# Routing tail: tables of the early tokens ahead of the late ranks, and identity turns in two gaps of TensorE

### Which function is being tuned?

```python
def _attn_ref(q, k, v):                       # q, k, v: 4 x 8 x 576 x 64
    scores = scale * np.matmul(q, k.transpose(0, 1, 3, 2))
    kth = np.partition(scores, -32, axis=-1)[..., -32:-31]
    scores = np.where(scores >= kth, scores, -1e9)
    attn = softmax(scores)                    # written out in the original
    return np.matmul(attn, v)

def _moe_ref(x, w_a, w_b, w_out):             # x: 2304 x 512, d_ff 1536
    return (x @ w_a) * (x @ w_b) @ w_out

def _moe2_ref(x, w_gate, w1, w2):             # 8 experts, 512 -> 1024 -> 512
    logits = x @ w_gate
    expert_idx = np.argmax(logits, axis=1)
    gate_w = softmax(logits)[np.arange(N), expert_idx]
    for e in range(E):
        mask = expert_idx == e
        out[mask] = gate_w[mask, None] * (np.maximum(x[mask] @ w1[e], 0.0) @ w2[e])
    return out
```

### Which lines change?

VectorE computes where each expert's tiles start, and then the slots and tables of the 17 early columns, before it takes up the ranks of the 3 late ones. The token products wait for the early table at column 0 and for the late one at column 17, where they waited at columns 0 and 10. The gate tables are made in two steps over all 20 columns instead of four over ten. TensorE does 16 transposes of the identity into the bank `sB` behind the last late row turn, and 20 more between the token products and the gate products; nothing reads what they write, and they wait for nothing.

```diff
--- before.py
+++ after.py
@@ -113,7 +113,7 @@
     KF1 = F1 // P
     MT = N // P + E - 1
     MTP = MT + MT % 2
-    R_GROUP = RT // 2
+    IN_GAP = (16, 20)
     assert D == 64 and H * D == DM and 2 * REST == P and MAIN == 4 and PAIRS == 4
 
     PLAN = dense_plan(SLOTS, KF, KD, SIZES, POSTS, A_FROM)
@@ -972,24 +972,28 @@
 
             dve.wait_ge(ranks_done, 1)
             ranks = tB[:, 0:(LATE + 1) * E].rearrange("p (t e) -> p t e", e=E)
-            step(dve.tensor_tensor(picked[:, late, :], ranks[:, 0:LATE, :], onehot[:, late, :], ALU.mult))
-            rows_within(late)
             step(dve.tensor_scalar(rounded[:, :], ranks[:, LATE, :], 0.5 * P - 0.5, TO_128, ALU.add, ALU.add))
             step(dve.tensor_scalar(filled[:, 1:1 + E], rounded[:, :], TO_128, float(P), ALU.subtract, ALU.max))
             step(dve.tensor_tensor_scan(tile_start[:, :], ones[:, 0:E], filled[:, 0:E], 0.0, ALU.mult, ALU.add))
-            step(dve.tensor_tensor(picked[:, :, :], onehot[:, :, :], across(tile_start[:, :], RT), ALU.mult))
-            step(dve.tensor_reduce(slot128[:, :], picked[:, :, :], AX.X, ALU.add))
-            step(dve.tensor_tensor(slot128[:, :], slot128[:, :], floor128[:, :], ALU.add))
-
-            def over_tiles(ap):
-                return ap.unsqueeze(2).broadcast_to([TP, R_GROUP, MTP])
-
-            for r in range(0, RT, R_GROUP):
-                g = slice(r, r + R_GROUP)
-                step(dve.tensor_tensor(is_tile[:, g, :], place128[:, :].unsqueeze(1).broadcast_to([TP, R_GROUP, MTP]),
-                                       over_tiles(slot128[:, g]), ALU.is_equal))
-                step(dve.tensor_tensor(of_token[:, g, :], is_tile[:, g, :], over_tiles(token[:, g]), ALU.mult))
+
+            def over_tiles(ap, n):
+                return ap.unsqueeze(2).broadcast_to([TP, n, MTP])
+
+            def place_tokens(t):
+
+                n = t.stop - t.start
+                step(dve.tensor_tensor(picked[:, t, :], onehot[:, t, :], across(tile_start[:, :], n), ALU.mult))
+                step(dve.tensor_reduce(slot128[:, t], picked[:, t, :], AX.X, ALU.add))
+                step(dve.tensor_tensor(slot128[:, t], slot128[:, t], floor128[:, t], ALU.add))
+                step(dve.tensor_tensor(is_tile[:, t, :], place128[:, :].unsqueeze(1).broadcast_to([TP, n, MTP]),
+                                       over_tiles(slot128[:, t], n), ALU.is_equal))
+                step(dve.tensor_tensor(of_token[:, t, :], is_tile[:, t, :], over_tiles(token[:, t], n), ALU.mult))
                 dve.sem_inc(of_token_ready, 1)
+
+            place_tokens(early)
+            step(dve.tensor_tensor(picked[:, late, :], ranks[:, 0:LATE, :], onehot[:, late, :], ALU.mult))
+            rows_within(late)
+            place_tokens(late)
 
 
             dve.wait_ge(exp_ready, 1)
@@ -1002,11 +1006,8 @@
             dve.sem_inc(row_ready, 1)
 
             step(dve.tensor_tensor(gate_lo[:, :], gate[:, :], gate_hi[:, :].bitcast(F32), ALU.subtract))
-            for r in range(0, RT, R_GROUP):
-                g = slice(r, r + R_GROUP)
-                for half, part_of in enumerate((gate_hi[:, :].bitcast(F32), gate_lo[:, :])):
-                    step(dve.tensor_tensor(of_gate[:, g, half, :], is_tile[:, g, :], over_tiles(part_of[:, g]),
-                                           ALU.mult))
+            for half, part_of in enumerate((gate_hi[:, :].bitcast(F32), gate_lo[:, :])):
+                step(dve.tensor_tensor(of_gate[:, :, half, :], is_tile[:, :, :], over_tiles(part_of[:, :], RT), ALU.mult))
             dve.sem_inc(of_gate_ready, 1)
 
             step(dve.tensor_tensor_scan(tile_end[:, :], ones[:, 0:E], filled[:, 1:1 + E], 0.0, ALU.mult, ALU.add))
@@ -1488,15 +1489,23 @@
             late_rank(LATE, 1, ones[AT_TAIL, :], onehot[AT_TAIL, RT - 1:RT, :], False, True).then_inc(ranks_done, 1)
             late_turn(2)
 
+            def keep_turning(times):
+
+                for _ in range(times):
+                    pe.transpose(sB[:, 0, 0:P], ident[:, :], ident[:, :])
+
+            keep_turning(IN_GAP[0])
+
             def valid(r):
                 return AT_TAIL if r % sum(POSTS) == sum(POSTS) - 1 else slice(0, P)
 
             for r in range(RT):
-                if r % R_GROUP == 0:
-                    pe.wait_ge(of_token_ready, r // R_GROUP + 1)
+                if r in (0, EARLY):
+                    pe.wait_ge(of_token_ready, 1 if r < EARLY else 2)
                 ins = pe.matmul(tB[:, 512:512 + MTP], is_row[valid(r), r, :], of_token[valid(r), r, :],
                                 start=r == 0, stop=r == RT - 1)
             ins.then_inc(tokens_done, 1)
+            keep_turning(IN_GAP[1])
             pe.wait_ge(of_gate_ready, 1)
             for r in range(RT):
                 ins = pe.matmul(tB[:, 0:2 * MTP], is_row[valid(r), r, :],
```

### What did one profiled run look like?

One profiled execution on the slowest core, in us unless ns is written; L12 is line 12 of the kernel. 1 busy time (PEld: TensorE's weight loads), 2 busy tenths in 40 slices (PEclk: granted clock), 3 DMA queues, 4 the chain that ended last, 5 costly groups with the idle time before them and its releaser, 6 DMA issues.

```text
span 1264.7 us, 23792 instructions
## 1 busy us (share of the span) xinstructions
PE 1179.8 (93%) x8132; PEld 1049.2 (83%) x8132; DVE 909.6 (72%) x1997; ACT 746.7 (59%) x1579; POOL 678.8 (54%) x714
## 2 busy tenths in 40 slices
PE   4666899999999999999999999999979999998998
PEld 3555789999799899889999979999767888887886
DVE  7999999999899998998999989500661553334500
ACT  5877777776788777778776667622014343433342
POOL 3766766544556545455554444422115776676833
PEclk9877899999999999999999999999969999998999
DMA  5221212311331320231131131051335135554100
GB/s 135 79 79 50 74 24 58 104 33 25 79 91 29 99 62 26 55 92 43 48 100 32 25 90 53 5 192 59 118 111 184 66 129 180 177 178 162 39 10 12
DMA packets 151284, 101.44 MB, mean 80 GB/s; under 512 B 81597, under 2 KB 130749, under 8 KB 151168
## 3 DMA queue, kind: packets, MB, share of 16 engines
q1 hardware_dynamic: 143664, 83.71, 22.8%
q0 software_dynamic: 4000, 11.28, 2.5%
q10 hardware_dynamic: 3504, 4.93, 1.1%
HBM read 90.46 MB, written 11.27 MB: 80 GB/s over the span
## 4 chain that ended last, share of the span: by engine, by line
PE 84%; DVE 12%; issue 1%; ACT 1%; POOL 0%; DMA 0%; POOLq 0%; SPq 0%; DVEq 0%; ACTq 0%
PE mB L1295 23%; PE mB L1308 15%; PE sB L1519 7%; PE mB L1519 7%; PE oB L1372 6%; PE sB L1347 6%; PE tB L1407 5%; DVE top L850 5%; DVE work L862 4%; PE mB L1524 3%; PE sB L1524 3%; PE tB L1559 2%; PE oB L1392 1%; PE mB L1318 1%; PE tB L1249 1%
## 5 line engine op out<-in xcount | busy, mean ns | idle before, releaser
L850 DVE MAX8 top<-work 128x8 f32<-128x576 f32 x432 | 304.2, 746 | 0.0
L662 POOL TENSOR_TENSOR score<-score,under 128x576 f32<-128x576 f32 x144 | 185.3, 1287 | 155.1 <-ACT under L1124 152.7
L1295 PE MATMUL mB<-x_hi,w_hi 128*128 128x256 f32 (+1 forms) x768 | 235.9, 307 | 4.7 <-POOL x_lo L703 2.4
L1295 PE MATMUL mB<-x_lo,w_hi 128*128 128x256 f32 (+1 forms) x768 | 228.4, 297 | 0.0
L1295 PE MATMUL mB<-x_hi,w_lo 128*128 128x256 f32 (+1 forms) x768 | 228.3, 297 | 0.0
L862 DVE MATCH_REPLACE8 work<-top,work 128x576 f32<-128x576 f32 x288 | 211.8, 743 | 0.0
L1308 PE MATMUL mB<-hT,wo 128*128 128x256 f32 (+1 forms) x768 | 195.2, 406 | 0.0
L1308 PEld LDWEIGHTS mB<-hT,wo 128*128 128x128 f32 x768 | 142.0, 190 | 35.1
L895 DVE CAST e_hi<-e_raw 128x4096 fp32r<-128x4096 f32 x16 | 48.1, 3004 | 161.3 <-SPq L635 115.8
L1295 PEld LDWEIGHTS mB<-x_hi,w_hi 128*128 128x128 f32 x768 | 146.9, 191 | 5.2 <-issue 2.6
L1295 PEld LDWEIGHTS mB<-x_lo,w_hi 128*128 128x128 f32 x768 | 147.1, 192 | 0.0
(11 more groups left out here) (179 smaller groups left out, 2415.7 us busy)
## 6 DMA issues: line engine op xcount, KB each, us to landing
e_raw<-in_moe_w_dram SPq DMA_DIRECT2D x16, 2048.0 KB, 12.2
wo<-in_moe_w_out_dram SPq DMA_DIRECT2D x32, 768.0 KB, 4.8
vsb<-in_v_dram SPq DMA_DIRECT2D x64, 128.0 KB, 2.5
qraw<-in_q_dram SPq DMA_DIRECT2D x63, 64.0 KB, 2.1
kraw<-in_k_dram SPq DMA_DIRECT2D x31, 128.0 KB, 2.5
rows_dram<-yrow ACTq DMA_DIRECT2D x15, 256.0 KB, 2.0
hT<-in_moe_w_a_dram SPq DMA_DIRECT2D x12, 256.0 KB, 3.1
hT<-in_moe_w_b_dram SPq DMA_DIRECT2D x12, 256.0 KB, 2.9
```

Of the source, the lines that this page charges most:

```text
L662: pool.tensor_tensor(score[:, m % RING, 0:S], score[:, m % RING, 0:S], under[:, :], ALU.subtract).then_inc(masked, 1)
L850: ins = dve.max(best8, src)
L1295: ins = pe.matmul(bank[:, 0:size], ww[:, w, kk, at], x[:, kk, 0:size], start=n == 0, stop=n == 3 * KD - 1)
```

### What were the times without the change?

| what | value |
|---|---|
| median of 3 runs | 1262.09 us (1261.81 to 1264.53) |
| the profiled execution | 1266.61 us, its span 1264.7 us |
| mean granted clock over the span | 0.965 |
| TensorE / VectorE busy, share of the span | 93% / 72% |
| granted clock, 919 to 921 / 921 to 923 us | 1.00 / 0.99 |
| granted clock, 923 to 926 us | 0.50 |
| granted clock, 944 to 946 / 947 to 949 us | 0.50 / 1.00 |
| first idle of TensorE in the tail | 3.65 us, ended by `of_token_ready` |
| second idle of TensorE in the tail | 2.60 us, ended by `of_gate_ready` |
| later idle of TensorE for an expert's weights | 3.4 us, once |

### What did the forecast say?

Everything behind the routing tail's chain of waits was taken as bound by TensorE, so the tail's saving reaches the end. 1.3 + 0.4 - 2.2 + 2.6 + 2.7 = about 5 us, giving 1257 us, range 1252.5 to 1261.8.

### Faster or slower?

The kernel needs nearly the same time, 0.25% less.

| | kernel before | changed kernel |
|---|---|---|
| median, 20 runs each, run together | 1264.57 us (1261.6 to 1266.96) | 1261.39 us (1258.44 to 1264.31) |
| ratio to before, with 95% interval | | 0.9975 [0.9967, 0.9983] |
| the profiled execution | 1266.61 us, span 1264.7 | 1260.39 us, span 1258.5 |
| mean granted clock | 0.965 | 0.971 |

The change gains 0.25%, 3.2 us by the medians. The base matters: the three runs shown ahead of the prediction had a median of 1262.09 us, the twenty runs beside the changed kernel 1264.57 us. A later session with 12 runs of the changed kernel gave 0.9964 [0.995, 0.9979].

A forecast was written before the change was run, and what follows sets the result against it.

The forecast's parts named there:

- The clock on the way in: Ahead of the token products: first turns expected not to hold the clock reliably, being among thin work; no gain counted.
- Earlier token products: Routing tail before the token products: shorter VectorE chain, 2.9 us against 4.1, starts them about 1.3 us earlier.
- The late table: During the token products: late columns take VectorE 2.8 us more, covered by 17 products at 0.26 us (4.4 us).
- The second gap: Between token and gate products: gate steps save 0.4 us, half-clock turns cost 2.2, gate products at regained clock save 2.6.
- The first tile: First expert tile's sixteen products: the clock brought back by the second turns saves 2.7 us.
- a clock that holds throughout: Routing tail into the first tile: gain of 7 to 9 us, limited by when the first gather lands.

### Why was the prediction right in direction and too large in the sum?

The main cause of the measured gain, as the traces have it: the new order (tables of the 17 early columns ahead of the late ranks, gate tables in two steps) and the first sixteen identity turns (transposes that nothing reads) together let TensorE enter the token products earlier and at the full clock; the twenty turns ahead of the gate products pay for their own overrun and little more. In the trace of the changed kernel the first tile's activation on ScalarE starts 3.48 us sooner after the first late-rank product than before (25.94 us instead of 29.42), in a second trace of it 3.41 us, and the medians of 20 runs differ by 3.18 us (ratio 0.9975 [0.9967, 0.9983]). With the order alone the kernel took 0.9997 [0.9984, 1.0011] of the time before, and with the turns alone 1.0014 [1.0, 1.0028]: neither gives the gain by itself. Which set of turns the order needs is read from traces and not from times. With the order and the first turns the ratio was 0.9984 [0.9969, 0.9999], with the order and the second turns 0.9991 [0.9977, 1.0004], and both intervals overlap that of the whole change.

- **The clock on the way in. This term was missed.** The prediction gave the first turns nothing, as they would not hold the clock reliably. The order cuts TensorE's idle ahead of the token products from 3.65 to 2.36 us; sixteen turns cover all but 0.6 us of that. In all four traces that have the order and the first turns, the first token products ran at the full clock, and all twenty took 4.13, 3.87, 3.5 and 3.5 us (the last two with 0.3 us of waiting). In the four with only one or neither they took 5.0 to 5.2 us; with the turns in the old order 1.91 us stayed idle and the clock fell as they began. So the first turns are worth 1.05 us or more once the order is new. They do not hold the clock to the end: in two of the four traces it fell inside the token products, 6.0 and 6.3 us after the first late-rank product, and in the other two, with the same code up to there, it did not.
- **Earlier token products.** Forecast 1.3 us from a shorter chain on VectorE, 2.9 us against 4.1, which by themselves give 1.2; the chain took 2.8 us, and the start came 1.30 us earlier. The late table came in time behind the 17 early columns where these ran in part at half clock, as the forecast had assumed (4.4 us). In the two traces at the full clock they took 2.65 us and TensorE waited 0.26 us for it.
- **The second gap.** Forecast: 0.4 us won by joined gate steps, 2.2 us lost to turns at half clock, 2.6 us won back by the gate products, together 0.8 us. Measured 0.63 us: the gap grew by 1.82 us, the gate products fell from 5.35 to 2.90 us. The mechanism held: the clock went from 0.50 to 1.00 at 932.9 us, inside the turns.
- **The first tile. This step failed.** The forecast was that its sixteen products would save 2.7 us because the clock would be back. They took 6.46 us and 6.64 us in two traces against 6.61 before. The clock came back for the gate products and fell again at about 936.3 us, while TensorE was busy with the four transposes right behind them; it returned at about 943 us. In all four traces with the twenty turns and plain gate products behind them, these ran at the full clock and it fell again, at the end of them or just behind. In two of the four it fell before TensorE went idle: in the changed kernel at 936.3 us, and with the order and only the twenty turns at 937.7 us, inside the gate products. So the 0.96 us of idle ahead of the tile is not what lost it. That the gate products did, busy as they are, is likely and not proved. With one more identity turn ahead of each gate product the clock never fell and the sixteen took about 3.8 us; but in that trace it had not fallen in the token products either, ahead of the edit.
- **And the saving would not all have arrived.** In that same trace the activation started 6.4 us sooner than before, and the forecast had 7 to 9 us for a clock that holds throughout. But GpSimd's gather took 5.03 us instead of 1.03, since it ended only after VectorE's split of the next expert's weights, and the interval from the second to the third tile grew from 12.25 to 13.85 us. The kernel took 0.9977 of the time before, no better than the change itself. The Trainium skill, in "SBUF — State Buffer", under "SBUF: two separate sides", says that VectorE and GpSimd share a port pair as an exclusive lock, and that a VectorE instruction with two SBUF inputs takes it only against a GpSimd operation that reads SBUF. The split has two such inputs and the gather reads its row numbers from SBUF; this trace fits, with 5.03 us against 1.03 and an end 0.9 us behind the split's.
- **The absolute time.** The forecast of 1257 us was 5.1 us below the three runs then at hand (1262.09). Twenty runs of the same kernel beside the changed one had 1264.57, so 1257 was 7.6 us below that. The measured 1261.39 us lies inside the range, near its upper end, and that owes something to chance: the base was 2.5 us higher and the gain smaller than thought. The gain was forecast as 5 us by the sum and was 3.2: the first tile's 2.7 us did not come, and 1.05 us in the token products had not been counted.
- **What looks like gain and is not.** The two profiled spans differ by 6.2 us, of which 2.56 us is one late tile behind a wait of 3.4 us for weights, 18.45 us before and 15.89 after. In the second trace of the changed kernel that tile took 18.48 us. Eight traces with the same code there show 15.9 to 18.5 us, five of them 17.3 to 17.5. The clock fell during the wait in four of them, 0.9 to 1.5 us behind its end in three, and not at all in the one of 15.89 us. Three tiles on, an interval takes 12.9 us in six of the traces, and 12.35 and 12.25 us in the two whose spans are compared here. The Trainium skill, in "TensorE: Matmul & The Clock Gate", under "What's actually happening", says that the monitor behind the clock runs freely and is not restarted by a kernel. The traces agree, with that late tile, and with the token products, in which the clock fell in two of four traces of the same code.

Open: why the turns in the old order are slower rather than neutral (its trace is of one of the fastest executions); why the order alone, 2.71 us ahead by the activation in its trace, shows 0.54 us in the medians; what loses the clock ahead of the first tile; and whether 20 second turns are too many, as no other count was run.

### What carries over to other kernels?

In this kernel filler work on TensorE paid where it closed a gap nearly completely (0.6 us left of 2.36), and not where 1.91 us stayed idle: shorten the gap first, then fill it, and count both together, because each alone may give nothing. Do not credit a regained clock to a later stage unless the stretch between keeps it; read the granted clock under each kind of product, busy or not. When two traces differ, compare them interval by interval, and take off any interval that varies between traces of the same code. Before a trace is taken as proof of an edit, check that it agrees with the others up to the edited line.

### What was not expected of the hardware?

- TensorE lost its full clock while it was busy: in the changed kernel at 926.1 us inside the token products, 1.5 us after an idle of 0.6 us, and at 936.3 us in the transposes behind the gate products; in the kernel with the order and the second turns at 937.7 us inside the gate products.
- A wait of 3.4 us, the same in every trace, left the tile with it at 15.89 us, where the clock did not fall, or up to 2.6 us longer, where it fell: 17.3 to 17.5, 18.45 and 18.48 us.
- What a full clock gives can be taken back: in the trace with the first tile 2.9 us sooner, GpSimd's gather behind VectorE's split took 1.6 us back within two tiles.
